# Attention on one core: transposes issued one by one between the v products and the score matmuls

### Which function is being tuned?

```python
def attention(q, k, v, proj):            # 2 x 8 heads, 768 rows, 64 columns
    q_bucket, k_bucket = hash_bits(q @ proj), hash_bits(k @ proj)
    mask = q_bucket[:, :, :, None] == k_bucket[:, :, None, :]
    scores = np.where(mask, q @ k.T / sqrt(64), -1e9)
    attn = np.exp(scores - scores.max(-1))
    return attn / (attn.sum(-1) + 1e-9) @ v

def moe(x):                              # x: 1536 x 512, 4 experts of width 1024
    return sum(p[:, e] * (np.maximum(x @ w1[e], 0) @ w2[e]) for e in range(4))

def moe2(x):                             # SoLU, LayerNorm with gain, second product
    h = x @ w_in
    return layer_norm(h * softmax(h)) * g_ln @ w_out
```

### What does the change do?

The functions that issued a whole score tile, a whole turned block row and both v products of a block row are cut into single instructions with the same waits and the same semaphore increments at their first and last parts. A new function `third` issues the six transposes of a third one by one: v product, transpose, v product, transpose and so on, then two transposes between the score matmuls. Each third now begins with a v product. The number of instructions, their operands and the orders of ScalarE and VectorE stay as they are.

```diff
--- before.py
+++ after.py
@@ -980,75 +980,83 @@
                                        start=(m == 0), stop=(m == len(passes) - 1))
                 mm.then_inc(slot_full, 1)
 
-            def scores(u, j):
-
+            def score_part(u, j, part):
+
+                if u >= STEPS:
+                    return
                 r, n = place[u, j], u // 2
                 s, h = n % 2, u % 2
-                if h == 0 and j == 0:
+                if part == 0 and h == 0 and j == 0:
                     pe.wait_ge(ops_in[s], MOVES * (n // 2 + 1))
                     pe.wait_ge(masks_in[s], MASKS * (n // 2 + 1))
-                if r >= 2:
+                if part == 0 and r >= 2:
                     pe.wait_ge(slot_taken, r - 1)
                 qc = slice((QT * h + j) * P, (QT * h + j + 1) * P)
-                for lhs, rhs, first in ((q_lomask[s], k_himask[s], True), (q_hihi[s], k_hilo[s], False)):
-                    for c in range(2):
-                        mm = pe.matmul(slot(r)[:, c, :], lhs[:, qc], rhs[:, c * HQ:(c + 1) * HQ], start=first, stop=not first)
-                mm.then_inc(slot_full, 1)
-
-            def turn(u, kb):
+                lhs, rhs = ((q_lomask[s], k_himask[s]), (q_hihi[s], k_hilo[s]))[part // 2]
+                c = part % 2
+                mm = pe.matmul(slot(r)[:, c, :], lhs[:, qc], rhs[:, c * HQ:(c + 1) * HQ], start=(part < 2), stop=(part >= 2))
+                if part == 3:
+                    mm.then_inc(slot_full, 1)
+
+            def turn_block(u, kb, j):
 
                 m, h = KB * u + kb, u % 2
-                if kb == 0:
+                if kb == 0 and j == 0:
                     pe.wait_ge(exp_done, QT * u + QT)
-                if m >= 3:
+                if j == 0 and m >= 3:
                     pe.wait_ge(pt_lo_done, m - 2)
-                for j in range(QT):
-                    mm = pe.transpose(turned(m)[:, j * P:(j + 1) * P], prob[h][j][:, kb * P:(kb + 1) * P], ident[:])
-                mm.then_inc(tr_full, 1)
-
-            def times_v(u, kb):
-
+                mm = pe.transpose(turned(m)[:, j * P:(j + 1) * P], prob[h][j][:, kb * P:(kb + 1) * P], ident[:])
+                if j == QT - 1:
+                    mm.then_inc(tr_full, 1)
+
+            def v_part(u, kb, part):
+
+                if u < 0:
+                    return
                 m, n = KB * u + kb, u // 2
-                if kb == 0:
+                if kb == 0 and part == 0:
                     pe.wait_ge(v_prepared, n + 1)
                     if u >= 1:
                         pe.wait_ge(pv_copied, u)
-                pe.wait_ge(pt_lo_done, m + 1)
-                for part, last in ((pt_hi, False), (pt_lo, True)):
-                    mm = pe.matmul(bank[:, PV, 0:HQ], v_hilo[n % 2][:, kb, :], part[:, m % PT, :],
-                                   start=(kb == 0 and not last), stop=(kb == KB - 1 and last))
-                mm.then_inc(pv_done, 1)
+                if part == 0:
+                    pe.wait_ge(pt_lo_done, m + 1)
+                mm = pe.matmul(bank[:, PV, 0:HQ], v_hilo[n % 2][:, kb, :], (pt_hi, pt_lo)[part][:, m % PT, :],
+                               start=(kb == 0 and part == 0), stop=(kb == KB - 1 and part == 1))
+                if part == 1:
+                    mm.then_inc(pv_done, 1)
+
+            def third(u, kb, v, score):
+
+                v_part(*v, 0)
+                turn_block(u, kb, 0)
+                v_part(*v, 1)
+                turn_block(u, kb, 1)
+                v_part(v[0], v[1] + 1, 0)
+                turn_block(u, kb, 2)
+                v_part(v[0], v[1] + 1, 1)
+                turn_block(u, kb + 1, 0)
+                score_part(*score, 0)
+                turn_block(u, kb + 1, 1)
+                score_part(*score, 1)
+                turn_block(u, kb + 1, 2)
+                score_part(*score, 2)
+                score_part(*score, 3)
 
             pe.wait_ge(plane_done, 1)
             bit_sums(0)
             for u, j in ((0, 0), (0, 1), (0, 2), (1, 0), (1, 1)):
-                scores(u, j)
+                for part in range(4):
+                    score_part(u, j, part)
             pe.wait_ge(ident_done, 1)
             for u in range(STEPS):
-                turn(u, 0)
-                turn(u, 1)
-                if u >= 1:
-                    times_v(u - 1, 2)
-                    times_v(u - 1, 3)
-                if u + 1 < STEPS:
-                    scores(u + 1, 2)
-                turn(u, 2)
-                turn(u, 3)
-                if u >= 1:
-                    times_v(u - 1, 4)
-                    times_v(u - 1, 5)
-                if u + 2 < STEPS:
-                    scores(u + 2, 0)
-                turn(u, 4)
-                turn(u, 5)
-                times_v(u, 0)
-                times_v(u, 1)
-                if u + 2 < STEPS:
-                    scores(u + 2, 1)
+                third(u, 0, (u - 1, 2), (u + 1, 2))
+                third(u, 2, (u - 1, 4), (u + 2, 0))
+                third(u, 4, (u, 0), (u + 2, 1))
                 if ("bits", u // 4 + 1) in place and u % 4 == 0:
                     bit_sums(u // 4 + 1)
             for kb in range(2, KB):
-                times_v(STEPS - 1, kb)
+                v_part(STEPS - 1, kb, 0)
+                v_part(STEPS - 1, kb, 1)
 
 
             def up(n, e, c, f):
```

### Where does the old version spend its time?

One profiled execution on the slowest core, in us unless ns is written; L12 is line 12 of the kernel. 1 busy time (PEld: TensorE's weight loads), 2 busy tenths in 40 slices (PEclk: granted clock), 3 DMA queues, 4 the chain that ended last, 5 costly groups with the idle time before them and its releaser, 6 DMA issues.

```text
span 906.6 us, 12938 instructions
## 1 busy us (share of the span) xinstructions
PE 887.6 (98%) x4416; PEld 762.9 (84%) x4416; DVE 375.9 (41%) x731; ACT 283.1 (31%) x585; POOL 371.0 (41%) x371
## 2 busy tenths in 40 slices
PE   4999999999999999999999999999999999999998
PEld 3999999999888888888888888888888888788886
DVE  4988898889412121212121211212121213755563
ACT  3888888888311111111010101011111111223222
POOL 4487655663572046602066401167220397411110
PEclk9999999999999999999999999999999999999999
DMA  8666668753340002100012100012100021000001
GB/s 242 170 186 165 186 182 214 196 131 90 91 186 0 0 23 93 70 0 0 0 46 93 46 0 0 0 69 80 36 0 0 0 84 55 12 24 23 12 23 47
DMA packets 25641, 65.22 MB, mean 72 GB/s; under 512 B 5536, under 2 KB 7712, under 8 KB 25480
## 3 DMA queue, kind: packets, MB, share of 16 engines
q1 hardware_dynamic: 23304, 59.12, 22.3%
q10 hardware_dynamic: 2304, 5.70, 2.5%
HBM read 36.80 MB, written 3.31 MB: 44 GB/s over the span
## 4 chain that ended last, share of the span: by engine, by line
PE 95%; DVE 2%; issue 2%; ACT 1%; POOL 1%; SPq 0%; DMA 0%; DVEq 0%; ACTq 0%; POOLq 0%
PE bank L1060 10%; PE bank L1073 10%; PE bank L1062 10%; PE bank L1075 10%; PE bank L1061 10%; PE bank L1074 10%; PE bank L1018 8%; PE bank L995 7%; PE bank L1006 7%; PE bank L1121 2%; PE bank L1123 2%; PE bank L1122 2%; PE bank L979 2%; PE bank L1093 2%; PE bank L1095 2%; PE bank L1094 2%
## 5 line engine op out<-in xcount | busy, mean ns | idle before, releaser
L892 DVE SCALAR_TENSOR_TENSOR g_lo<-bank,g_hi 128x512 fp32r<-128x512 f32 x96 | 66.4, 691 | 344.3 <-ACT g_hi L732 344.3
L732 ACT ACTIVATE g_hi<-bank 128x512 fp32r<-128x512 f32 x96 | 57.4, 598 | 456.9 <-PE bank L1062 456.9
L564 POOL TENSOR_TENSOR y_acc<-y_acc,y_part 128x512 f32<-128x512 f32 x48 | 60.9, 1306 | 270.0 <-DVE y_part L898 270.0
L829 DVE TENSOR_TENSOR pt_lo<-bank,pt_hi 128x384 fp32r<-128x384 f32 x192 | 97.3, 549 | 2.3 <-ACT pt_hi L668 2.3
L822 DVE TENSOR_SCALAR_CACHE_REDUCE masked<-bank 128x768 f32<-128x768 f32 x96 | 91.6, 956 | 15.2 <-PE bank L995 8.8
L659 ACT ACTIVATE prob<-masked,row_min 128x768 f32<-128x768 f32 x96 | 90.1, 939 | 9.4 <-issue 5.4
L668 ACT ACTIVATE pt_hi<-bank 128x384 fp32r<-128x384 f32 x192 | 84.1, 491 | 27.4 <-PE bank L1006 27.4
L1006 PE MATMUL bank<-ident,prob 128*128 128x128 f32 x576 | 79.3, 272 | 1.3 <-DVE pt_lo L829 1.1
L1060 PE MATMUL bank<-x_hi,wa_hi 128*128 x192 | 74.8, 390 | 0.0
L1062 PE MATMUL bank<-x_hi,wa_lo 128*128 x192 | 74.7, 389 | 0.0
L1073 PE MATMUL bank<-g_hi,wa_hi 128*128 128x512 f32 x192 | 74.7, 389 | 0.0
(11 more groups left out here) (137 smaller groups left out, 1675.1 us busy)
## 6 DMA issues: line engine op xcount, KB each, us to landing
w_raw<-weights_in SPq DMA_DIRECT2D x40, 512.0 KB, 3.3
q_hihi<-q_hi SPq DMA_DIRECT2D x30, 192.0 KB, 4.3
k_raw<-k_t SPq DMA_DIRECT2D x8, 384.0 KB, 5.3
v_raw<-v_in SPq DMA_DIRECT2D x8, 384.0 KB, 5.0
k_himask<-k_hi SPq DMA_DIRECT2D x16, 192.0 KB, 4.7
k_hilo<-k_hi SPq DMA_DIRECT2D x16, 192.0 KB, 4.7
k_hilo<-k_lo SPq DMA_DIRECT2D x16, 192.0 KB, 4.9
rec_wide<-rec_rows SPq DMA_DIRECT2D x16, 192.0 KB, 3.3
```

What stands on the lines that cost most here:

```text
L829: dve.tensor_tensor(pt_lo[:, m % PT, :], turned(m), f32(pt_hi[:, m % PT, :]), ALU.subtract).then_inc(pt_lo_done, 1)
```

### What were the times without the change?

| | before |
|---|---|
| median of 3 runs | 908.88 us |
| profiled execution | 908.57 us (span 906.6 us) |
| TensorE busy (whole span) | 887.6 us, 98% |
| 40 to 70 us, inside attention: TensorE busy | 30.00 of 30.00 us |
| same stretch: VectorE, ScalarE busy | 27.06 us, 24.77 us |
| same stretch: granted TensorE clock | 1.00 |
| chain that ended last, by engine | TensorE 95% |
| one transpose (line 1006), mean recorded time | 272 ns |

### Faster or slower?

Slower: a run takes 5.8% more time than it did.

The changed kernel takes 961.39 us (median of five runs, 960.71 to 962.73) where the kernel before takes 908.88 us (five runs): 1.0575 times as long, 95% interval 1.056 to 1.0589, or 52.5 us more. The forecast was 960 us.

What follows compares the result with a forecast made beforehand. The prediction took TensorE to bound attention and expected a wait of 1.82 us, 1.66 us more than before, in each of 31 steps: 51 us more, with little on top, so 960 us, range 944 to 974.

Steps and rivals of the forecast that it cites:

- The spacing of the instructions does not change: Attention on TensorE: a product takes 0.174 us, transposes start 0.11 us apart, and the order should hardly change this.
- The change lengthens a chain over ScalarE and back: Attention's middle third: its last transpose stands 1.59 us in, before 0.55; from there to the waiting product 2.28 us.
- The waiting product also moved to the front: Attention's last third: waiting product first, before behind six transposes; 3.87 us from middle third's start in place of 2.05.
- VectorE's differences are not the limit: Attention: VectorE's differences keep up with 0.1 us to spare, so little comes on top of the predicted loss.
- The strongest way to the other side: Attention: the copy is not late after all, the old 0.16 us goes in 31 steps, time 904 us; faster: 0.03.

### Why was the prediction right?

**The spacing of the instructions does not change (right, nearly).** A step of attention is three thirds, each of six transposes, four v products and four score matmuls. The prediction said that a product takes 0.174 us and a transpose 0.11 us of TensorE's time wherever they stand, so that a third would stay 2.05 us long. After the change a product and a transpose together take 0.288 us (transposes start at 123.55 and 124.99 in the trace, five pairs apart) in place of 0.284, and an unhindered third 2.07 us. That is 0.06 us a step, about 2 us in all: a small cost of the interleaving, which the prediction put at nothing.

**The change lengthens a chain over ScalarE and back (right; this is the main cause).** The changed kernel is 52.5 us slower because one copy on ScalarE, for which TensorE waits in every step, comes later; with that copy moved forward in ScalarE's order, and nothing else, 48.3 us came back. One PSUM bank collects the v products, and the first product of a step waits until ScalarE has copied out the sums of the step before. In ScalarE's order this copy stands behind both rounded block rows of the middle third and an exponential. The changed kernel issues the last transpose of the middle third 1.62 us into it, forecast 1.59, where it stood 0.55 us in. From that transpose over the copy's end to the product it takes about as long as before: 124.99 to 127.26 is 2.27 us, where it was 122.40 - 120.08 = 2.32. The prediction's sum carried 2.28 for this chain, although its own rows give 2.32; with 2.32 it would have come to 31 x 1.70 = 53 us in place of 51.

**The waiting product also moved to the front (right).** Six transposes, 0.66 us of work, stood before it in its third; now it comes first. From the start of the middle third to the product it is 3.89 us, forecast 3.87; the wait is 1.82 us, where 0.16 us stood before. In 31 steps that is 31 x 1.66 = 51 us, and the measured loss is 52.5 us. That the forecast lies within 1.4 us is in part luck: the wider spacing adds 2 us that it left out, and about 1 us is missing elsewhere, most of it in the second stretch of four steps, which lost 6.1 us where the later ones lost 6.9.

The runs bear out the chain and the late transposes. With the copy moved in ScalarE's order ahead of the second block row, and TensorE's new order kept whole, the kernel took 913.1 us: 48.3 us came back. With the copy moved past the exponential alone it took 933.6 us: the exponential's 0.9 us in 31 steps. With only the middle third interleaved, and the product back behind its six transposes, it took 939.9 us, where an interleaving that costs by itself would have given about 926. The product's move to the front was not run alone: the 21.9 us that this last run leaves over fit its 31 x 0.66 = 20.5 us.

**VectorE's differences are not the limit (right).** The prediction left 0.1 us to spare there and added nothing. All 26 waits of TensorE's weight loads from 30 to 250 us in the changed kernel fall on the v product behind the copy, and moving the copy removed nearly all of this time. From 30 to 235 us TensorE then waited for a difference three times, 2.0 us in all, against twice and 1.3 us before the change. The 0.1 us itself was not measured.

**The strongest way to the other side** needed a copy that is not late, so that the old 0.16 us a step would go and the time be 904 us. Even with the copy moved ahead, 0.13 us of wait stayed in the middle third, and four steps took 27.46 us against 27.33 before; the time was 913.1 us. Of the 3.9 us by which that kernel is slower than the one before, about 1 us is this (31 x 0.03); most of the rest lies in the first steps and in the last ones, from the last hash bits to the MLP stage (44.9 us in place of 43.1). It was not taken apart further. Nor was the copy moved in the kernel before the change, where the same wait costs 31 x 0.16 = 5 us.

Why the busy time misled: before the change TensorE was busy for all of 30 us in the middle of attention, and yet it waited 0.16 us in every step. The records of overlapping matmuls covered the gap; only the distance between the starts of two rows of transposes, 2.21 us against 2.05, showed it. The Trainium skill, page "Perfetto Trace Analysis", section "Identifying the Most-Contended Engine", says that matmul busy share is a poor measure of how near TensorE is to its limit, and that the share of the weight loads, beside that of the arithmetic done, is a better one. The trace before agrees: from 100 to 130 us the matmuls fill all 30.00 us and the weight loads 28.90. But the weight loads' share does not measure the wait either: with the copy moved forward they fill 27.83 us of the same stretch, although the product does not wait longer there than before (0.13 us a step, before 0.16). And from before to after both shares of the span fell by five points, the matmuls' from 98% to 93% and the weight loads' from 84% to 79%.

ScalarE starts its instructions in the order of its program: in the changed kernel the last product of the sums to be copied starts at 124.16 and ends at 124.58 by its record, and yet their copy did not begin before 126.60, as the exponential ahead of it ended. With the copy moved ahead of that exponential it began at 122.91, 0.33 us after its last product's end. The Trainium skill, page "TensorE: Matmul & The Clock Gate", section "Architectural detail: the array is 16x 32x32, not 1x 128x128", states that ScalarE's queue is a strict FIFO; the trace agrees, with 2.0 us from the product's end to the copy's start.

### What carries over to other kernels?

Spreading a producer's instructions over a stretch makes its last result late, even if the engine issues the same work in nearly the same time: here that result moved from 0.55 to 1.62 us into a third. Follow that last result through every in-order queue behind it until it meets an instruction of the first engine again. A small wait that is already there, here 0.16 us a step, says that the loop has no slack, and what the producer moves back and the consumer moves forward is then paid almost in full: here 1.07 and 0.66 us cost 1.66 us a step. When such a loop closes over an engine that works in order, look first for independent work in front of the instruction that releases the loop: moving one copy in ScalarE's order gave back 48.3 of 52.5 us. The interleaving itself brought nothing: even then the kernel took 913.1 us, more than the 908.9 without it.

### What did the hardware show?

Alternating transposes of 128 columns with products of 384 columns hid neither behind the other: a pair takes 0.288 us in the changed kernel, and the two take 0.11 + 0.174 = 0.284 us by their spacing in the kernel before. Whether it is the load of the next operand or the transpose itself that sets the 0.11 us, no run here shows.

The releaser in the record of a wait for several semaphores can be the wrong engine: GpSimd was named for half of the waits of the changed kernel, had ended 0.74 us before the copy of ScalarE, and without any change on GpSimd nearly all of the waiting went when the copy moved; there the product started 0.9 us before GpSimd's instruction ended.
